# One task list over all batches, with two rows tasks of a batch placed behind the next token mixing

## The edit

The tasks of all batches stand in one list. Tasks `rows` 3 and 4 of a batch come behind the token mixing of the next. The steps of a batch are dealt out anew; ScalarE does a step's first task before the copy of the turned block only where it is `hidden`, `channel` or `token_mix`. The waits are the same as before, their counts taken from the new list.

```diff
+SPLIT_ROWS = 3
 def mlp_tasks():
...
+    tasks = []
+    for b in range(B):
+        rows = [(b, "rows", 0 if i < BLOCKS[0][1] else 1, i, 0) for i in range(NT)]
+        tasks.append((b, "token_mix", 0, 0, 0))
+        if b:
+            tasks += waiting
+        tasks += [(b, "mixed", k, 0, c) for k in range(2) for c in range(KC)]
...
+        tasks += rows[:SPLIT_ROWS]
+        waiting = rows[SPLIT_ROWS:]
+    return tasks + waiting
...
 def tasks_by_step():
-        ready = NTASK * b - (TAIL if at < ALONE else 0)
-        if b == 1 and at < 2:
-            want = at
-        elif at < 2:
-            ready = NTASK * (b - 1)
-            want = 4 if at == 0 else TAIL
-        elif at == 2:
-            want = 1
+        if b == 1:
+            want = 0 if at == 0 else 1 if at == 1 else 3 if at in (6, 15, 17, 26) else 2
         else:
-            want = 3 if j in (6, 8) else 2
-        if n == NBLK - 1 or at == ALONE - 1:
-            want = PER_GROUP
-        take = max(0, min(want, ready - done))
+            want = 4 if at == 0 else 3 if at in (3, 5, 6, 8, 15, 17, 24, 26) else 2
...
 def scalar(act):
-            for t in fill[:1]:
+            long = [t for t in fill[:1] if TASKS[t][1] in ("hidden", "channel", "token_mix")]
+            for t in long:
                 task(t)
             if n == ALONE:
                 copy_out(p - 1, 1)
...
                 copy_out(p, 0)
-            for t in fill[1:]:
+            for t in fill[len(long):]:
                 task(t)
```

More of the change, by code:

```diff
@@ L61, in mlp_tasks @@
-    return tasks
-TASKS = mlp_tasks()
[L65 to L70, removed]
+    tasks = []
[5 more added lines that the diff above has]
+        tasks += [(b, "mixed", k, 0, c) for k in range(2) for c in range(KC)]
+        for r in range(NQ):
+            for k in range(2):
+                tasks += [(b, "hidden", k, r, q) for q in range(QUARTER)]
+                tasks += [(b, "channel", k, r, c) for c in range(KC)]
+        tasks += [(b, "gate", k, 0, 0) for k in range(2)]
+        tasks += [(b, "logits", k, 0, 0) for k in range(2)]
+        tasks += rows[:SPLIT_ROWS]
+        waiting = rows[SPLIT_ROWS:]
@@ L73, in emptied @@
+    return tasks + waiting
+TASKS = mlp_tasks()
+INDEX = {task: t for t, task in enumerate(TASKS)}
+BY_ACT = [kind in ("token_mix", "mixed", "hidden", "gate", "rows") for _, kind, *_ in TASKS]
+BY_DVE = [kind in ("token_mix", "mixed", "hidden", "channel", "logits") for _, kind, *_ in TASKS]
 def emptied(by, t):
-    batch, m = divmod(t, NTASK)
-    return sum(by) * batch + sum(by[:m + 1])
+    return sum(by[:t + 1])
 def tasks_by_step():
-    plan = []
+    plan = [[] for _ in range(ALONE)]
     done = 0
-    for n in range(NBLK):
+    for n in range(ALONE, NBLK):
@@ L84, in tasks_by_step @@
         b, at = divmod(n, ALONE)
[L85 to L88, removed]
-        ready = NTASK * b - (TAIL if at < ALONE else 0)
-        if b == 1 and at < 2:
-            want = at
-        elif at < 2:
-            ready = NTASK * (b - 1)
-            want = 4 if at == 0 else TAIL
-        elif at == 2:
-            want = 1
-        else:
-            want = 3 if j in (6, 8) else 2
-        if n == NBLK - 1 or at == ALONE - 1:
-            want = PER_GROUP
@@ L101, in tasks_by_step @@
-        take = max(0, min(want, ready - done))
[L102 to L105, removed]
+        if b == 1:
+            want = 0 if at == 0 else 1 if at == 1 else 3 if at in (6, 15, 17, 26) else 2
+        else:
+            want = 4 if at == 0 else 3 if at in (3, 5, 6, 8, 15, 17, 24, 26) else 2
+        plan.append(list(range(done, done + want)))
+        done += want
+    assert done == INDEX[B - 2, "channel", 1, NQ - 1, KC - 1] + 1
@@ L106, in tasks_by_step @@
+    while done < len(TASKS):
+        take = min(3, len(TASKS) - done)
         plan.append(list(range(done, done + take)))
@@ L124, in last_user @@
     b, r = divmod(g, NQ)
-    return b * NTASK + GROUP0 + r * PER_GROUP + (PER_GROUP // 2 + QUARTER - 1 if i < 2 else PER_GROUP - 1)
+    return INDEX[b, "hidden" if i < 2 else "channel", 1, r, QUARTER - 1]
 EARLY_AT = [n for n in range(STEPS, ALONE) if n % STEPS in (6, 7, 8, 1) and n > STEPS + 5]
@@ L141 @@
 SPLIT_AT = pieces_by_step()
-LAST = NTASK * (B - 1)
-FIRST_UPPER = [LAST + TASKS.index(("channel", k, r, c)) for r in (1, 2) for k in range(2) for c in (1, 3)]
-FIRST_LOAD = STEP_OF[LAST + 2 * KC] + 1
+FIRST_UPPER = [INDEX[B - 1, "channel", k, r, c] for r in (1, 2) for k in range(2) for c in (1, 3)]
+FIRST_LOAD = STEP_OF[INDEX[B - 1, "mixed", 1, 0, KC - 1]] + 1
 SPARE = 80
@@ L364, in store_rows @@
         def store_rows(t):
-            b, m = divmod(t, NTASK)
-            r = TASKS[m][2]
+            b, _, _, r, _ = TASKS[t]
             rows = ROWS[r]
@@ L420, in sync @@
             for t in FILL[n]:
-                if TASKS[t % NTASK][0] == "rows":
+                if TASKS[t][1] == "rows":
                     store_rows(t)
@@ L427, in sync @@
                 if n == FIRST_LOAD:
-                    sp.wait_ge(task_done, B * NTASK - NTASK + 1 + 2 * KC)
+                    sp.wait_ge(task_done, INDEX[B - 1, "mixed", 1, 0, KC - 1] + 1)
                     sp.wait_ge(rows_stored[0], 16 * 3 * (B - 1))
@@ L547, in gpsimd @@
         first_weights.constants(pool)
-        pool.wait_ge(dve_task, emptied(BY_DVE, B * NTASK - 1))
+        pool.wait_ge(dve_task, emptied(BY_DVE, len(TASKS) - 1))
     def rows_in_memory(pool):
@@ L555, in rows_left_banks @@
     def rows_left_banks(pe):
-        pe.wait_ge(act_task, emptied(BY_ACT, B * NTASK - 1))
+        pe.wait_ge(act_task, emptied(BY_ACT, len(TASKS) - 1))
     def tensor(pe):
@@ L666, in task @@
         def task(t):
-            b, m = divmod(t, NTASK)
-            kind, k, r, c = TASKS[m]
+            b, kind, k, r, c = TASKS[t]
             g = NQ * b + r
@@ L684, in task @@
                     pe.wait_ge(v4_made, 3)
-                    pe.wait_ge(dve_task, emptied(BY_DVE, b * NTASK))
+                    pe.wait_ge(dve_task, emptied(BY_DVE, INDEX[b, "token_mix", 0, 0, 0]))
                 nc.tensor.matmul(bank[:, 0:w], g4[:, c * P:(c + 1) * P], v4[:, START[k]:START[k] + w], start=True, stop=True)
@@ L691, in task @@
                 if r == 0 and c == 0:
-                    pe.wait_ge(dve_task, emptied(BY_DVE, b * NTASK + KC * (k + 1)))
+                    pe.wait_ge(dve_task, emptied(BY_DVE, INDEX[b, "mixed", k, 0, KC - 1]))
                 if k == 0 and c == 0:
@@ L703, in task @@
                     if c == 0:
-                        pe.wait_ge(dve_task, emptied(BY_DVE, t - QUARTER + q))
+                        pe.wait_ge(dve_task, emptied(BY_DVE, INDEX[b, "hidden", k, r, q]))
                     for n, (a, of) in enumerate(((w_hi, hid_hi), (w_hi, hid_lo), (w_lo, hid_hi))):
@@ L708, in task @@
                 pe.wait_ge(loaded_gate, 32)
-                pe.wait_ge(dve_task, emptied(BY_DVE, b * NTASK + NTASK - TAIL - 1 - (1 - k) * (QUARTER + KC)))
+                pe.wait_ge(dve_task, emptied(BY_DVE, INDEX[b, "channel", k, NQ - 1, KC - 1]))
                 for d in range(KC):
@@ L837, in task @@
         def task(t):
-            b, m = divmod(t, NTASK)
-            kind, k, r, c = TASKS[m]
+            b, kind, k, r, c = TASKS[t]
             bank = mlp_banks[:, 512 * (t % 2):512 * (t % 2) + 512]
             w = WIDTH[k]
-            if BY_ACT[m]:
+            if BY_ACT[t]:
                 act.wait_ge(task_done, t + 1)
@@ L962, in write_x @@
             if b:
-                dve.wait_ge(task_done, (b - 1) * NTASK + 2 + k * KC + pp)
+                dve.wait_ge(task_done, INDEX[b - 1, "mixed", k, 0, pp] + 1)
             cols = slice(pp * P, (pp + 1) * P)
@@ L992, in task @@
                 if r == 0:
-                    dve.wait_ge(act_task, emptied(BY_ACT, b * NTASK + KC * k + c + 1))
+                    dve.wait_ge(act_task, emptied(BY_ACT, INDEX[b, "mixed", k, 0, c]))
                 else:
-                    dve.wait_ge(dve_task, emptied(BY_DVE, t - PER_GROUP))
+                    dve.wait_ge(dve_task, emptied(BY_DVE, INDEX[b, "channel", k, r - 1, c]))
                 nc.vector.tensor_tensor(z_at(k, c, 0, w), bank[:, 0:w], z_at(k, c, 0, w), ALU.add).then_inc(dve_task, 1)
@@ L1050, in vector @@
                 task(t)
-        dve.wait_ge(dve_task, emptied(BY_DVE, B * NTASK - 1))
+        dve.wait_ge(dve_task, emptied(BY_DVE, len(TASKS) - 1))
     return (sync, gpsimd, tensor, scalar, vector), rows_in_memory, rows_left_banks
```

## The computation

```python
attn = softmax over the scores >= max(scores) - tau          # 4 batches, 8 heads, 576 tokens, 64 wide
x = attn @ v, heads side by side                             # [4, 576, 512]
u = x + (x^T @ U @ V)^T                                      # token mixing, rank 32
z = u + relu(u @ w_ch1) @ w_ch2                              # 512 -> 2048 -> 512
logits, local_gate from z; one of 8 experts for each token   # 512 -> 1024 -> 512
out = p[e] * (relu(z @ w1[e]) @ w2[e])
```

## Baseline

| | before |
|---|---|
| time, median of 3 (us) | 1133.67 |
| profiled execution: time / span (us) | 1133.18 / 1131.4 |
| PE (TensorE) busy | 1055.7 us, 93% |
| VectorE (DVE), ScalarE (ACT), GpSimd (POOL) busy | 45%, 42%, 33% |
| PE share of the chain that ended last | 83% |
| granted PE clock, 702 to 720 us | 0.84 |
| granted PE clock, 470 to 500 us | 1.00 |
| ScalarE's waits for the stores of z_rows | 12.1 us, 9 times |

### Profiler output for the unedited kernel

The page is one execution under the profiler, slowest core; times in us unless marked ns, Lnnn a source line. Parts: engine busy times, 40 slices in busy tenths (PEclk is TensorE's granted clock), DMA queues, the critical chain, the costliest instruction groups (busy, mean ns, idle before and its releaser), DMA issues.

```text
span 1131.4 us, 19936 instructions
## 1 busy us (share of the span) xinstructions
PE 1055.7 (93%) x7054; PEld 920.0 (81%) x7055; DVE 512.6 (45%) x1000; ACT 469.8 (42%) x894; POOL 367.9 (33%) x340
## 2 busy tenths in 40 slices
PE   6998999999789999988999997999959999999995
PEld 5765889999579999957999995999847887788784
DVE  4665544544354454535445441222364543335631
ACT  5775534444454444445444342122213432334620
POOL 5455122643213264331326422279210111111111
PEclk9999999999999999999999998999959999999998
DMA  7886051624334261434325113341155533155511
GB/s 162 194 184 182 19 137 49 164 67 126 118 80 93 92 164 53 124 122 93 77 88 143 55 40 98 112 140 49 38 181 168 176 121 124 63 167 183 181 41 32
DMA packets 110649, 127.26 MB, mean 112 GB/s; under 512 B 67213, under 2 KB 67213, under 8 KB 110544
## 3 DMA queue, kind: packets, MB, share of 16 engines
q1 hardware_dynamic: 104480, 114.54, 35.7%
q0 software_dynamic: 3520, 10.75, 3.0%
q10 hardware_dynamic: 2544, 0.59, 0.2%
HBM read 87.90 MB, written 10.22 MB: 87 GB/s over the span
## 4 chain that ended last, share of the span: by engine, by line
PE 83%; ACT 4%; DVE 3%; issue 3%; DMA 3%; SPq 1%; POOL 1%; POOLq 0%; ACTq 0%; DVEq 0%
PE mlp_banks L706 18%; PE mlp_banks L698 18%; PE p_down L1365 11%; PE p_up L1365 9%; PE aux L655 7%; PE score_banks L631 6%; PE score_banks L638 5%; DMA xg<-mlp_rows,gather_at 1%; PE p_turn L1385 1%; DMA mlp_rows<-z_rows 1%; PE aux L598 1%; PE p_x L1358 1%; PE mlp_banks L681 1%; DVE stat L939 1%; ACT et_first L824 1%
## 5 line engine op out<-in xcount | busy, mean ns | idle before, releaser
L798 ACT ACTIVATE ex<-score_banks,stat 128x576 f32<-128x576 f32 x132 | 97.8, 741 | 182.4 <-DVE stat L939 182.4
L477 POOL CAST w_hi<-stage 128x1024 fp32r<-128x1024 f32 x64 | 66.6, 1040 | 291.2 <-PE mlp_banks L698 245.6
L698 PE MATMUL mlp_banks<-u_hi,w_hi 128*128 128x320 f32 (+1 forms) x512 | 157.1, 307 | 3.0 <-ACT u_hi L848 2.3
L706 PE MATMUL mlp_banks<-hid_hi,w_hi 128*128 128x320 f32 (+1 forms) x512 | 158.2, 309 | 0.9 <-DVE hid_lo L988 0.9
L948 DVE SCALAR_TENSOR_TENSOR ex<-score_banks,stat,ex 128x576 f32<-128x576 f32 x132 | 107.7, 816 | 108.2 <-ACT stat L802 106.8
L482 POOL TENSOR_TENSOR w_lo<-stage,w_hi 128x1024 fp32r<-128x1024 f32 (+1 forms) x70 | 154.0, 2202 | 4.8
L698 PE MATMUL mlp_banks<-u_hi,w_lo 128*128 128x320 f32 (+1 forms) x512 | 151.3, 296 | 0.0
L706 PE MATMUL mlp_banks<-hid_hi,w_lo 128*128 128x320 f32 (+1 forms) x512 | 151.3, 296 | 0.0
L706 PE MATMUL mlp_banks<-hid_lo,w_hi 128*128 128x320 f32 (+1 forms) x512 | 151.3, 296 | 0.0
L698 PE MATMUL mlp_banks<-u_lo,w_hi 128*128 128x320 f32 (+1 forms) x512 | 151.2, 295 | 0.0
L1365 PE MATMUL p_down<-weights,hid_upper 128*128 x336 | 111.8, 404 | 5.7 <-issue 5.7
(11 more groups left out here) (231 smaller groups left out, 1973.9 us busy)
## 6 DMA issues: line engine op xcount, KB each, us to landing
stage<-in_moe_w_ch SPq DMA_DIRECT2D x64, 512.0 KB, 3.8
w_raw<-in_moe_w SPq DMA_DIRECT2D x64, 512.0 KB, 5.2
q_tiles<-q_parts SPq DMA_DIRECT2D x30, 320.0 KB, 3.8
q_tiles<-q_parts SPq DMA_DIRECT2D x60, 160.0 KB, 4.2
k_tiles<-k_parts SPq DMA_DIRECT2D x60, 144.0 KB, 3.5
raw_q<-in_q SPq DMA_DIRECT2D x32, 128.0 KB, 3.1
raw_v<-in_v SPq DMA_DIRECT2D x32, 128.0 KB, 2.8
raw_k<-in_k SPq DMA_DIRECT2D x28, 128.0 KB, 2.7
```

Source lines behind the costliest of these rows:

```text
L477: nc.gpsimd.tensor_copy(w_hi[:, n % RING], stage[:, n % 2]).then_inc(w_upper, 1)
L698: last = nc.tensor.matmul(bank[:, 0:w], ch1(a, g, d, c), of[:, d, cols], start=(d == 0 and n == 0), stop=(d == KC - 1 and n == 2))
L706: last = nc.tensor.matmul(bank[:, 0:w], ch2(a, g, q, c), of[:, q, 0:w], start=(q == 0 and n == 0), stop=(q == QUARTER - 1 and n == 2))
L798: nc.scalar.activation(ex_of(n), score_of(n), ACT.Exp, bias=stat[:, n % 4, 0:1], scale=-1.0).then_inc(exp_done, 1)
```

## A guess before measuring

PE sets the time (busy 115.96 of 118.00 us inside a batch), so only its idle time at boundaries can go. Gains of 3, 4 and 2 us, 9 minus 2.5, give 6.5 us: 1127.2 us, range 1122.5 to 1131.0.

## Timing with the edit

New time over old: 0.9945, so faster.

The changed kernel took 1127.78 us (median of 6 runs, 1126.47 to 1130.02), the kernel before 1134.18 us beside it (6 runs, 1132.74 to 1136.85). The ratio is 0.9945, with a 95% interval of 0.9929 to 0.9962: 0.55% faster, 6.4 us by the medians. The profiled execution took 1126.47 us, its span is 1124.7 us.

What follows compares the result with a forecast made beforehand.

Steps and rivals of the forecast that it cites:

- Only idle time of PE (TensorE) where batches meet can be given back: At the three batch boundaries: no matmul changes, so only PE's idle 6.1, 3.4 and 3.2 us, 12.7 us together, can go.
- The empty step cost the scores 2.48 us; 3 us over two boundaries: Step 71 and the second boundary: two tasks in step 71 cover nearly all the scores' wait for the turned block's copy; 3 us.
- Spread over three steps, with the token mixing between them, the rows tasks wait for no store; 4 us over the first two boundaries: First two boundaries: five rows tasks in one step ran at their stores' pace; spread out they wait for none, saving 4 us.
- At the third boundary, the token mixing ahead of the last two rows tasks gives 2 us: Third boundary: the token mixing's copy and subtraction run while PE turns rows, easing the first mixed task's 2.11 us wait; 2 us.
- 2 to 3 us come back because short steps hold less work than the chain of scores, minimum, exponential, mask and turn wants: Steps of two short tasks: some waiting moves there, and late row stores may hold mixed copies; 2 to 3 us taken back.
- The clock: Third boundary: the clock fell to 0.94; a shorter gap keeping it up would save up to 3 us more, only in the range.

## Afterwards

### Why the prediction was right, and where its steps were not

The forecast was 1127.2 us, and 1127.78 us were measured. The cause of the outcome, as the runs show it: two parts of the change gain some 5 us each and a third takes 4 to 7 us back. The parts are: the MLP tasks dealt out evenly over the steps of the attention; two of the five rows tasks of a batch (transposes of z, copied by ScalarE and stored) moved behind the next token mixing, here called the split; and a new order of ScalarE's copies. With the tasks dealt out evenly over the steps and nothing else changed, the kernel took 1131.24 us (ratio 0.9955 to the kernel before, -5.1 us by it, -3.5 us by the medians). With everything but the split, it took 1135.07 us (ratio 0.9994); the whole change has 0.9945, so that the split is worth 5.6 us. ScalarE's new order alone (the copy of the turned block goes ahead of a short first task) made the kernel before slower, to 1140.09 us (ratio 1.0039, +4.4 us), and with it taken out of the changed kernel the time was 1123.26 us (ratio 0.9883). Each ratio is known to about 0.2%, so a difference of two is known to some 3 us; the signs of the three are firm, and runs at an equal mean clock give the same ones; the exact shares are not firm.

- **Only idle time of PE (TensorE) where batches meet can be given back.** Mostly right. Between the boundaries nothing moved (137.60 us from block 81 to 106 in both kernels), and PE's idle time in the four stages that changed fell by 5.3 us. It missed the first steps of batch 0's MLP, where a second mixed task now stands in step 38: 84.30 us with the old steps and 83.21 us with the new, both at full clock.
- **The empty step cost the scores 2.48 us; 3 us over two boundaries.** The mechanism was right and the wait is gone. The term was too small for what even steps bring: 5.1 us when done alone, with 1.1 us of it at the head of batch 0 and 0.7 us at the third boundary, where the sum had put nothing.
- **Spread over three steps, with the token mixing between them, the rows tasks wait for no store; 4 us over the first two boundaries.** This step failed in what it would give. The store waits nearly went (12.1 us in 9 waits became 2.5 in 2), and so did PE's wait of 5.7 us at the rows transposes, but PE then waited for ScalarE at the mixed tasks, the first work behind the token mixing: its waits there and at the first hidden task behind them rose from 5.1 to 14.9 us. At the second boundary, at full clock in both kernels, the whole change gained 0.51 us. It was the split that removed the store waits, not the spreading: with the rows tasks spread but all ahead of the token mixing, ScalarE still waited 13.8 us for stores, and at the first boundary PE stood 3.19 us for the copy and subtraction of the token mixing behind the last one. That kernel had a ratio of 0.9994, and evening out (-5.1 us) and ScalarE's order (+4.4 us) make up all of it, so that no gain of spreading by itself can be seen, though three ratios together leave over 3 us open.
- **At the third boundary, the token mixing ahead of the last two rows tasks gives 2 us.** Right mechanism, too small. The copy of the token mixing no longer stands behind the last store, and the first mixed task, which stood 2.11 us, no longer waits, though the rows transposes ahead of it now stand 1.07 us. Between two kernels that both ran this stretch at full clock, one with all the change and one with ScalarE's order alone, it took 36.73 and 40.58 us: 3.85 us, of which even steps gave 0.7 and the split about 3.
- **2 to 3 us come back because short steps hold less work than the chain of scores, minimum, exponential, mask and turn wants.** The mechanism is seen, and a second one beside it that the forecast did not price at all. With ScalarE's old order in the changed kernel, PE's waits at the mixed tasks and the hidden task behind them were 11.0 us against 5.1 before; in step 111, the larger part of the wait was for exponential and limit. The new order then put the copy of the turned block in front of rows and mixed copies whose PSUM bank PE needed next, and they were 14.9 us. The order cost 1.40 us at the second boundary with both kernels at full clock, and 4.4 us in all.
- **The clock.** It was counted only in the range. In the one pair of profiles, the third boundary's half clock (about 6.8 us of it, worth about 1.8 us) was gone after, and about 6 us of half clock had come at the first. Over the runs the mean granted clock was 0.979 for both kernels (6 runs changed, 29 before), so the clock does not explain the result.

So that the total came within 0.6 us was in part luck, as terms missed both ways: even steps and the split gave more than forecast, spreading by itself gave nothing that can be seen, and an unpriced reordering took the rest back.

ScalarE takes its instructions in their written order, as the Trainium skill says in "PSUM — Partial Sum Buffer", section "Engine vs sequencer instructions": the queues of ScalarE, VectorE and GpSimd are strictly first in, first out. The traces agree: the rows copy whose transposes had begun at 503.48 us, and taken 0.60 us, started only at 506.89 us, behind exponential, limit and the copy of the turned block. That rule makes an order of copies a cost of its own, and reading it into the diff would have given the missing term its sign.

### What to carry to other kernels

A reordering inside one in-order engine has to be priced for both of its customers: which bank or buffer does each of the two copies free, and who asks for it first. A step without filler work, between two halves of a pipeline that need each other, shows as a wait of a few microseconds at one line, and evening out the filler is cheap and can be tested alone. When a small wait vanishes, look at the same engine's next wait before counting the gain.

### What the runs showed of the hardware

Where batches meet, the granted clock falls to half (1.2 GHz instead of 2.4) for a few microseconds, at places that change from kernel to kernel. In the two profiles here it fell behind a stretch in which PE had stood idle for a good part, and stayed down while PE was busy again. The kernel before, at its third boundary (length, then PE's busy time; the clock is the third number from the end):

```profile
698.00:700.00 2.00, 1.01 (x9) 1.04 (x10) 0.69 (x1) 0.29 (x2) 0.00 (x0) 1.00 0.31 66
...
702.00:704.00 2.00, 1.77 (x9) 1.50 (x8) 0.43 (x1) 1.06 (x4) 0.00 (x0) 0.50 0.00 0
```

The changed kernel, at its first boundary, where PE had waited 2.28 us at a mixed task:

```profile
306.00:308.00 2.00, 0.61 (x6) 0.61 (x6) 0.83 (x2) 1.92 (x5) 0.00 (x0) 1.00 0.42 98
...
310.00:312.00 2.00, 2.00 (x12) 1.09 (x11) 0.86 (x3) 0.92 (x2) 0.00 (x0) 0.50 0.97 201
```

There it fell once more at 326 us, behind 2 us that held 0.05 us of PE's work.

The kernel before, in two runs on one chip, took 1133.09 us at a mean clock of 0.980 and 1139.86 us at 0.973. The Trainium skill says in "TensorE: Matmul & The Clock Gate", Part 1, that the clock has two levels, and that how many matmuls of one kernel run at the lower one is run-variable. The traces agree: whole 2 us stretches stand at 1.00 or at 0.50, and the mean differs between runs of one kernel.

A low clock makes PE's busy time longer and its idle time shorter at once: the third boundary had 6.5 us of idle time at 0.92 before and 7.8 us at 1.00 with ScalarE's order alone, while its length fell from 42.40 to 40.58 us. So neither idle time nor length compares two kernels alone; stretches at the same clock do, as far as one profile of each kernel goes.
